# The second layer's helper work taken off GpSimd and given to VectorE and ScalarE, weight factors prepared in other steps

**Trace summary.** One profiled execution on the slowest core, in us unless ns is written; L12 is line 12 of the kernel. 1 busy time (PEld: TensorE's weight loads), 2 busy tenths in 40 slices (PEclk: granted clock), 3 DMA queues, 4 the chain that ended last, 5 costly groups with the idle time before them and its releaser, 6 DMA issues.

```text
span 951.5 us, 17695 instructions
## 1 busy us (share of the span) xinstructions
PE 897.8 (94%) x6633; PEld 884.9 (93%) x6633; DVE 641.1 (67%) x1163; ACT 438.8 (46%) x1086; POOL 630.4 (66%) x545
## 2 busy tenths in 40 slices
PE   9999999999999999999987999999876679999998
PEld 8999999999999999999986999899876679999998
DVE  6677339375573664745558865757456899999993
ACT  6766434535345453353443555546554533334430
POOL 7886469697695776956535564636444677878772
PEclk9999999999999999999998999999987989999999
DMA  7665542632525235230032332422532524443441
GB/s 196 188 190 137 116 124 67 144 94 78 127 50 124 73 80 126 68 95 2 22 115 66 93 149 100 166 100 104 184 111 90 171 88 134 133 152 121 136 127 45
DMA packets 115125, 106.75 MB, mean 112 GB/s; under 512 B 40544, under 2 KB 97888, under 8 KB 115040
## 3 DMA queue, kind: packets, MB, share of 16 engines
q1 hardware_dynamic: 114880, 105.47, 38.4%
q10 hardware_dynamic: 160, 0.15, 0.0%
HBM read 71.63 MB, written 33.95 MB: 111 GB/s over the span
## 4 chain that ended last, share of the span: by engine, by line
PE 72%; DVE 10%; issue 5%; POOL 5%; DMA 3%; SPq 2%; ACT 2%; DVEq 0%; POOLq 0%
PE pY L1103 17%; PE pH L1098 15%; PE pY L1227 9%; PE pY L1200 6%; PE pH L1227 4%; PE pS L913 3%; PE pO L1227 3%; PE pH L1200 3%; PE pS L1227 3%; PE pO L1200 2%; POOL g_hl L495 2%; DMA w_fourth<-w_out 2%; PE pS L1200 1%; PE pS L916 1%; PE pH L1064 1%
## 5 line engine op out<-in xcount | busy, mean ns | idle before, releaser
L1103 PE MATMUL pY<-g_hl,w_hl 128*128 128x288 f32 x1536 | 236.9, 300 | 1.3 <-POOL g_hl L495 1.3
L1098 PE MATMUL pH<-x_hl,w_hl 128*128 128x288 f32 x1428 | 216.1, 300 | 9.4 <-DVE act L1708 9.4
L1103 PEld LDWEIGHTS pY<-g_hl,w_hl 128*128 128x128 f32 x1536 | 212.9, 190 | 3.1 <-POOL g_hl L495 2.1
L1098 PEld LDWEIGHTS pH<-x_hl,w_hl 128*128 128x128 f32 x1428 | 199.0, 191 | 11.0 <-DVE act L1708 11.0
L495 POOL TENSOR_TENSOR g_hl<-act,g_hl 128x288 fp32r<-128x288 f32 x128 | 106.5, 832 | 130.0 <-ACT g_hl L1262 130.0
L1227 PE MATMUL pY<-w_hl,g_hl 128*128 128x256 f32 x720 | 99.0, 286 | 11.5 <-POOL g_hl L495 6.1
L1200 PE MATMUL pY<-x_hl,w_hl 128*128 128x384 f32 x456 | 92.0, 346 | 18.3 <-DVE g_odd L1993 9.9
L1708 DVE SCALAR_TENSOR_TENSOR act<-act,pH 128x288 f32<-128x288 f32 x128 | 57.3, 448 | 74.1 <-ACT act L1316 72.8
L1227 PEld LDWEIGHTS pY<-w_hl,g_hl 128*128 128x128 f32 x720 | 92.4, 194 | 12.0 <-issue 12.0
L1262 ACT ACTIVATE g_hl<-act 128x288 fp32r<-128x288 f32 x128 | 56.8, 444 | 99.3 <-DVE act L1708 99.2
L1200 PEld LDWEIGHTS pY<-x_hl,w_hl 128*128 128x128 f32 x456 | 82.3, 194 | 21.3 <-DVE g_odd L1993 11.1
(11 more groups left out here) (232 smaller groups left out, 1764.5 us busy)
## 6 DMA issues: line engine op xcount, KB each, us to landing
g_loaded<-g_scratch SPq DMA_DIRECT2D x36, 512.0 KB, 3.8
vd_f<-vp SPq DMA_DIRECT2D x64, 144.0 KB
g_scratch<-g_even SPq DMA_DIRECT2D x24, 384.0 KB, 2.7
g_scratch<-g_odd SPq DMA_DIRECT2D x24, 384.0 KB, 2.3
qk_f<-qk SPq DMA_DIRECT2D x31, 292.0 KB, 3.5
v_loc<-vp SPq DMA_DIRECT2D x24, 240.0 KB, 5.2
score_bands<-act SPq DMA_DIRECT2D x42, 114.8 KB, 2.5
x_scratch<-y_sb SPq DMA_DIRECT2D x8, 576.0 KB, 3.5
```

The lines of the kernel that those rows point to most:

```text
L1098: last = pe.matmul(pH[:, f % 2, 0:T1], w_in(wp, f)[:, c, :], x1[:, par, mp, c, :], start=c + n == 0, stop=c == C - 1 and n == 2)
L1103: last = pe.matmul(pY[:, c, 0:T1], w_out(wp, f)[:, c * P:(c + 1) * P], g_hl[:, f % RING, mp, 0:T1], start=f + n == 0, stop=f == NF - 1 and ...
```

**Timings so far.**

- time, median of 3 runs: 952.06 us (949.1 to 952.47)
- profiled execution, time / span: 953.32 us / 951.5 us
- PE busy: 897.8 us (94%)
- DVE busy: 641.1 us (67%)
- ACT busy: 438.8 us (46%)
- POOL busy: 630.4 us (66%)
- granted TensorE clock, mean over the span: 0.977

**Reference program.**

```python
def _moe_ref(x, w_in, w_out):          # first layer, 2304 tokens, 512 -> 2048 -> 512
    h = x @ w_in
    g = h * (1.0 / (1.0 + np.exp(-h)))
    return (g @ w_out).astype(np.float32)

def _moe2_ref(x, w_in, w_out, s, b):   # second layer, same sizes
    h = x @ w_in
    r = np.maximum(h, 0.0)
    g = s * (r * r) + b
    return (g @ w_out).astype(np.float32)
```

**Change tried.** In the second layer and in the last tile of the first, all low parts are made on VectorE. The even block is squared on VectorE by one instruction that also applies the maximum with zero, and scaled on ScalarE; the odd block is squared on ScalarE and scaled on VectorE. GpSimd has nothing to do there. Three weight factors are prepared in the last tile of the first layer where six were, the other five in up steps 0 to 4. For the down product, weights 8 to 12 are summed in steps 18 to 22 after the step's other sums rather than ahead of them, with low parts one step later; 13, 14 and 15 come between the first down groups. Token factors are made in other places of a step. DMA issues are reordered to match, stores use one semaphore per buffer, the order of the down groups is written as a list (its order is as before), and the output sums of a tile are placed ahead of the fourth group's preparation.

The diff, cut to its core (semaphore declarations and renamed waits are left out):

```diff
-X_LOW_VE, X_LOW_GP = [0, 1, 3, 5], [2, 4, 6]
 
 DORDER = [1, 2, 6, 5, 3, 7, 4]
 E_RING, O_RING = 3, 2
@@ -162,19 +161,27 @@
 GSLOTS = 4
 
 
-
-X_SUMS_F, X_HIGH_F = {1: (0, 1), 2: (2, 3)}, {3: (0, 1), 4: (2, 3), 5: (4,), 6: (5,), 7: (6,)}
-X_LOW_VE_F, X_LOW_GP_F = {4: 0, 6: 1, 8: 3, 11: 5}, {5: 2, 7: 4, 9: 6}
-W_SUMS_F = {5: 0, 7: 1, 9: 2, 10: 3, 12: 4, 14: 5}
-W_LOW_F = {6: 0, 8: 1, 10: 2, 11: 3, 13: 4, 15: 5}
-W_STEP = {0: 6, 1: 7, 18: 8, 19: 9, 20: 10, 21: 11, 22: 12, 23: 13}
+DOWN = [(m, j) for m in range(ND) for j in range(NG)]
+
+
+
+X_SUMS_F, X_HIGH_F = {3: (0,), 4: (1, 2), 5: (3,)}, {3: (1,), 4: (0, 3), 5: (2, 4), 6: (5,), 8: (6,)}
+X_LOW_F = {5: 0, 6: 1, 7: 2, 11: 3, 14: 4, 15: 5}
+W_HIGH_F, W_SUMS_F, W_LOW_F = {7: 0, 9: 1, 12: 2}, {7: 0, 9: 1, 12: 2}, {8: 0, 10: 1, 13: 2}
+
+W_SUMS_AT = {(i - 3, "c"): i for i in range(3, PAIRS)}
+W_SUMS_AT.update({(i + 10, "c"): i for i in range(PAIRS, PAIRS + 5)})
+W_RAW_HIGH_AT = {(i - 3, "d"): i for i in range(3, PAIRS)}
+W_RAW_HIGH_AT.update({(i + 10, "c"): i for i in range(PAIRS, PAIRS + 5)})
+W_SUM_HIGH_AT = {(n, "d"): i for (n, _), i in W_SUMS_AT.items()}
+W_RAW_LOW_AT = {(n + 1, "b"): i for (n, _), i in W_SUMS_AT.items()}
+W_SUM_LOW_AT = {(n + 1, "c"): i for (n, _), i in W_SUMS_AT.items()}
 
 W_OVER = [((i + 1) * SEVEN * 4 * P - 1) // (16 * P) for i in range(PAIRS)]
 
-X_SUMS_AT = {-5: 0, -4: 1, -3: 2, -2: 3}
+X_SUMS_AT = {(-3, "b"): 0, (-3, "c"): 1, (-2, "b"): 2, (-2, "c"): 3}
 X_HIGH_AT = {(-2, "d"): (0,), (-1, "b"): (1,), (-1, "c"): (2, 3), (-1, "d"): (4,), (0, "b"): (5,), (0, "c"): (6,)}
-X_LOW_VE_AT = {(-1, "a"): 0, (-1, "d"): 1, (0, "a"): 3, (0, "d"): 5}
-X_LOW_GP_AT = {(-1, "b"): 2, (0, "a"): 4, (0, "b"): 6}
+X_LOW_AT = {(-1, "b"): (0,), (-1, "c"): (1, 2), (0, "b"): (3,), (0, "c"): (4, 5), (1, "b"): (6,)}
...
                 load_first_x2()
                 store_x2(N1 - 2)
-                for k in range(PAIRS):
+                for k in range(PAIRS - 2):
                     load_factors(k)
                 store_x2(N1 - 1)
-                for n in range(STEPS + 2):
+                load_factors(PAIRS - 2)
+                for n in range(STEPS):
                     if n == 1:
                         load_x2(1)
-                    if n in [t * PAIRS + 1 for t in range(1, NU - 1)]:
+                    if n == 2:
+                        load_factors(PAIRS - 1)
+                    if n in [t * PAIRS + 2 for t in range(1, NU - 1)]:
                         load_x2(n // PAIRS + 1)
-                    if n in W_STEP and W_STEP[n] >= PAIRS:
-                        load_factors(W_STEP[n])
-                    if n == STEPS - PAIRS + 2:
+                    if 0 <= n - 2:
+                        store_odd(n - 2)
+                    if 0 <= n - 1:
+                        store_even(n - 1)
+                    if n == STEPS - PAIRS + 1:
                         load_group(0)
+                    if n > STEPS - PAIRS:
+                        load_factors(n - 1 - STEPS + 2 * PAIRS)
+                    if n == STEPS - 2:
                         load_group(1)
-                    if n == STEPS:
-                        load_factors(2 * PAIRS - 2)
-                        load_factors(2 * PAIRS - 1)
-                        load_group(2)
-                    if n == STEPS + 1:
-                        load_group(3)
-                    if 0 <= n - 2 < STEPS:
-                        store_odd(n - 2)
-                    if 0 <= n - 1 < STEPS:
-                        store_even(n - 1)
+                load_group(2)
+                store_even(STEPS - 1)
+                store_odd(STEPS - 2)
+                load_group(3)
+                store_odd(STEPS - 1)
+                load_factors(2 * PAIRS - 1)
                 for g in range(4, GROUPS2):
...
                     if r in (4, 5, 6, 7):
-                        sc.wait_ge(x2_summed, 4 * t + 4)
+                        sc.wait_ge(x2_summed, 4 * t + {5: 1, 7: 2, 6: 3, 4: 4}[r])
                     elif t == 0:
-                        sc.wait_ge(first_x_loaded, 64)
+                        sc.wait_ge(first_x_loaded[0 if r == 1 else 1], 32)
                     else:
                         sc.wait_ge(x_tile_loaded, 16 * t)
                     if t >= 2 and k == 0:
                         sc.wait_ge(p4_done, PAIRS * (t - 1))
                     elif t and k:
-                        used, value = {1: (p5_done, 0), 2: (p2_done, 0), 3: (p2_done, 0), 4: (p4_done, -1),
-                                       5: (p6_done, 0), 6: (p7_done, 0)}[k]
-                        sc.wait_ge(used, PAIRS * t + value)
+                        used = {1: p5_done, 2: p1_done, 3: p2_done, 4: p3_done, 5: p6_done, 6: p7_done}[k]
+                        sc.wait_ge(used, PAIRS * t)
                     copy(xs[:, x_slot(t, k), 0], x_factor(t, k)).then_inc(x2_high, 1)
...
+                def square_odd(n):
+                    sc.wait_ge(c22_relu, n + 1)
+                    sc.wait_ge(c21_relu, n + 1)
+                    sc.activation(odd(n), odd(n), ACT.Square).then_inc(odd_squared, 1)
+
                 def up_step(n):
 
                     own, behind = n < STEPS, 1 <= n <= STEPS
-                    by_scalar = n - 1 >= STEPS - PAIRS
-                    job = W_STEP.get(n)
 
                     def factors(place):
                         for t, at in from_next(n):
                             for k in X_HIGH_AT.get((at, place), ()):
                                 x_high2(t, k)
+                        if (n, place) in W_RAW_HIGH_AT:
+                            w_raw_high(W_RAW_HIGH_AT[n, place])
+                        if (n, place) in W_SUM_HIGH_AT:
+                            w_sum_high(W_SUM_HIGH_AT[n, place])
 
                     if own:
                         keep_p5(n)
+                        factors("b")
                         keep_p1(n)
                     if n == 0:
                         y_out1(N1 - 1)
                     if behind:
-                        relu_even(n - 1)
-                    factors("b")
-                    if job is not None:
-                        w_raw_high(job)
-                    if behind:
+                        scale_even(n - 1)
                         relu_c22(n - 1)
                     factors("c")
-                    if job is not None:
-                        w_sum_high(job)
                     if own:
                         keep_p53(n)
-                    if behind and by_scalar:
-                        scale_even(n - 1)
                     if behind:
                         relu_c21(n - 1)
+                        square_odd(n - 1)
                     factors("d")
-                    if n == STEPS - 4:
-                        g_raw_high(0)
-                        g_sum_high(0)
 
                 sc.wait_ge(sb_loaded, 32)
                 for n in range(STEPS):
                     up_step(n)
-                g_raw_high(1)
+                    if n == STEPS - PAIRS + 1:
+                        g_raw_high(0)
+                        g_sum_high(0)
+                    if n == STEPS - 1:
+                        g_raw_high(1)
+                g_sum_high(1)
                 up_step(STEPS)
-                g_sum_high(1)
-                w_raw_high(2 * PAIRS - 2)
-                w_sum_high(2 * PAIRS - 2)
-                g_raw_high(2)
-                g_sum_high(2)
-                w_raw_high(2 * PAIRS - 1)
-                w_sum_high(2 * PAIRS - 1)
-                for g in range(3, GROUPS2):
+                for g in range(2, GROUPS2):
+                    if g in (3, 4):
+                        w_raw_high(2 * PAIRS - 3 + (g - 3))
+                        w_sum_high(2 * PAIRS - 3 + (g - 3))
+                    if g == 4:
+                        w_raw_high(2 * PAIRS - 1)
+                        w_sum_high(2 * PAIRS - 1)
                     g_raw_high(g)
                     g_sum_high(g)
...
+                def w_low_raw(k):
+                    i = pair_of(k)
+                    ve.wait_ge(w2_raw_high, k + 1)
+                    ve.wait_ge(w2_summed, 4 * k + 4)
+                    split_lo(ve, wc[i][:, 0:3, 1], wc_f[i][:, 0:3, 1], wc[i][:, 0:3, 0], w2_raw_low)
+
+                def g_low_last(t, f):
+                    ve.wait_ge(L[0].ghi, t * NF + f + 1)
+                    split_lo(ve, g_hl[:, f % RING, 1, 0:T1], L[0].act[:, f % RING, 0:T1], g_hl[:, f % RING, 0, 0:T1],
+                             L[0].g_split)
+
                 for f in range(NF):
                     gate1(N1 - 1, f)
                     for k in X_SUMS_F.get(f, ()):
                         x_sums2(0, k)
-                    if f in X_LOW_VE_F:
-                        x_low2(0, X_LOW_VE_F[f])
-                    if f in W_LOW_F:
-                        w_low_sums(W_LOW_F[f])
                     if f in W_SUMS_F:
                         w_sums(W_SUMS_F[f])
+                    if f in X_LOW_F:
+                        x_low2(0, X_LOW_F[f])
```

(199 more changed lines are left out.)

66 lines of the change are left out of this document (18 added, 48 removed).

**Forecast.** The prediction took TensorE to set the time. Gains of 29 us in the last six up steps, 5 in earlier ones and about 5 at the first down groups made 39, 913 us; plus 3 for hitches, 916 us, range 903 to 936.

**After the run.** The edit saved 6.0% of the run time.

The changed kernel takes 894.35 us (four runs, 893.7 to 894.78) against 951.79 us for the kernel before: a ratio of 0.940, 95% interval 0.938 to 0.942, or 57.4 us less. The profiled run has a span of 892.9 us, against 951.5.

The account below looks back on a forecast made before the run.

Parts of the forecast that it names:

- the first half of the mechanism: VectorE in the last up steps and first down groups: weight sums stretched by GpSimd running beside it, ahead of sums releasing TensorE.
- the long sums: VectorE weight sums between 680 and 780 us: 1.20 and 2.02 us where the same sum elsewhere takes 0.41.
- The step that failed: The summed gain of 39 us: last six up steps 29, earlier up steps 5, first down groups about 5.
- 29 us for the last six: Last six up steps: from 72 us to 43, a gain of about 29 us.
- 5 for the earlier ones: Earlier up steps: 5 us gained from small waits.
- The forecast gave 5 us: First down groups: about 5 us gained; the down stretch where TensorE is already unbroken gains nothing.
- Its strongest case against itself: Down groups: VectorE's 4.7 us proves over 5.0, pace 6.2 us a group, 43 us more, about 958 us; 0.07 for slower.
- The expected wait for the late down weights: First down groups: 8 to 10 us of waiting for weights 13 to 15 remain.
- its 374 matmuls from 680 to 780 us: Last up steps and first down groups: about 240 up and 134 down matmuls, 57 us of work spread over 100.
- its terms for a weight pair: VectorE in an up step: four sums at 0.35, low parts at 0.95 and 1.2, given as 3.7 us.
- The allowance of 3 us for new hitches: Whole kernel: 3 us allowed for new hitches, taking the forecast from 913 to 916 us.

**Why the prediction was wrong.**

**The main cause of the outcome.** The change took 57.4 us off, and most of it because it emptied GpSimd and so ended the waits that GpSimd's instructions cause in VectorE. While GpSimd executes, VectorE's instructions with two SBUF operands wait: the 128x256 sum takes 0.42 us alone and up to 2.07 us beside GpSimd. Three times show that GpSimd's work sets the time, and the places of the weight work do not: the changed kernel with unneeded work put on GpSimd, in all its places, took 956.8 us, slower than the kernel before (952.7 beside it); with GpSimd idle and the weight work put back nearly in its old places it took 897.0 us, against 894.4 for the change as made; the kernel before with GpSimd's work kept and only the weight work moved took 942.2 us. How the gain divides between VectorE's waits and the moves that came along with emptying GpSimd is shown only in part (see the end of this section).

The Trainium skill, page "SBUF — State Buffer", section "SBUF: two separate sides", says that VectorE and GpSimd take a shared pair of ports as a lock for a whole instruction, VectorE when it runs in a two-port mode or has two SBUF inputs, the latter only against a GpSimd instruction that reads SBUF. The traces agree: the wait follows the length of GpSimd's instruction (a 128x256 sum took 0.83 us beside 256-element instructions that read SBUF and 1.26 beside 512-element ones), and sums with one PSUM operand stayed at 0.43 and 0.55 us.

**The direction and the first half of the mechanism were right.** The forecast laid the long sums to GpSimd and counted 0.35 us of VectorE's time for each once it was idle; four in a row then took 1.52 us.

**The step that failed: the sum had no term for the last tile of the first layer.** The stretch from 500 to 560 us stood in the table with 52.14 of 60 us busy and a clock of 0.91, and the forecast left it at zero, without a reason. It gave 17.9 us. The signs were the same as in the last up steps: a 5.33 us wait of VectorE for a DMA ahead of the token sums, weight sums of 1 to 2 us each between two gates, and 9.4 us of waits of TensorE for gates, with matmuls slowed behind the longest ones (twelve took 3.25 us in place of 1.85). The tile's gain has sources that overlap: with only the weight work moved, GpSimd still working, it gave 11.6 us; with everything as changed but unneeded work on GpSimd, 15.0; with GpSimd emptied and the token sums moved but all six weight pairs kept in the tile, 15.8; moving the token sums alone gave 2.9 us in one trace and nothing measurable in the time. Either fewer sums or short ones let the gates come in time.

**The up steps were right in size, in part by luck.** The forecast gave 29 us for the last six (72 to 43 us) and 5 for the earlier ones; they gave 28.8 (74.8 to 46.0) and 4.6. But it explained the 29 by two things at once, short sums and sums placed behind those that release TensorE, and the second was not needed: with GpSimd idle, going back nearly to the old places cost 0.5 us in all up steps. With GpSimd working, the new places alone took 10.8 us off the last six, yet left the up steps at 216.3 us, because the first eight took three weight pairs over from the tile before and became 12.7 us longer. Four sums that take 5.6 us in place of 1.5 delay somebody wherever they stand in a 7.2 us step.

It also left out a path. VectorE's waits for the weight loads (22.4 us in six before the change, none after) came from SyncE's list, where each load stood behind two stores, and the odd block's store waited for a scaling at the end of VectorE's step. The change moved this scaling near the head. One of these waits, of 6.07 us, kept TensorE waiting 3.54 us in a step in which each weight sum took 0.42 us, so short sums alone would not have closed that hole.

**The down groups.** The forecast gave 5 us, and 7.3 came. Its strongest case against itself, that VectorE would need over 5.0 us for a down group and then set a pace of 6.2, did not come: VectorE was busy 18.65 us in 20 us, four groups, with TensorE unbroken. The low parts were a little dearer than forecast (0.69, 0.42 and 1.23 us for 512, 256 and 1024 elements, where it had 0.95 and 1.15 us in all). With GpSimd kept busy that pace broke (39.8 us more behind the up steps), so the danger that was named was real, and the idle GpSimd averted it. The expected wait for the late down weights came too, 5.3 us, in place of 8 to 10.

**Small slips of the forecast** change nothing: its 374 matmuls from 680 to 780 us count some twice (366 start there, 236 up and 130 down), and its terms for a weight pair add up to 3.55 us, not 3.7.

**The allowance of 3 us for new hitches** had no counterpart in the up steps: TensorE's waits inside them are 2.0 us in all.

Together: 34 + 5 - 3 = 36 us forecast, 17.9 + 33.4 + 7.3 = 58.6 us found between the two traces. The failed term makes 17.9 of the missing 22.6 us.

**What stays open.** In the up steps unneeded work on GpSimd brought back 17.0 us with 256-element instructions and 22.3 us with 512-element ones, of the 35.2 us between the changed kernel and the one that had the new weight places and GpSimd's real work. In the last six steps it brought back 9.5 and 13.1 of 28.8 us. The real instructions have up to 768 elements and take up to 2.86 us, so longer waits may be the rest. Not ruled out are the odd block's earlier scaling with the earlier weight loads, late results of GpSimd itself, and the even block's scaling on ScalarE in all steps: no run has any of these by itself.

**What to carry to other kernels.**

Work that is "offloaded" to GpSimd is not free for VectorE: before splitting elementwise work between them, compare VectorE's time for one shape with GpSimd silent and with it busy, in the same trace. If the short durations make all of it fit on VectorE within TensorE's step, take GpSimd out of that stage altogether; if GpSimd has to work, give VectorE the instructions that read PSUM and keep GpSimd's instructions short. Where a load comes late, look in the list of the engine that issues it: a store ahead of it may be waiting for the very engine that needs the load. When a mechanism has been found in one stretch, go through every other stretch in which the busy share or the clock dips and give each a term in the sum.

**What the runs showed of the hardware.**

- VectorE's wait is set by the other's instruction. A 128x256 sum takes 0.42 us alone. Beside a run of 256-element instructions of GpSimd each took 0.83 us, beside 512-element ones 1.26 us, and the two engines took turns: four sums in a row beside GpSimd's real work took 2.07, 1.50, 1.68 and 0.43 us.
- A one-input instruction can be held up as well: scaling 128x768 elements from SBUF to SBUF took 0.67 us at the median and 2.20 us at the longest in the kernel before. The Trainium skill counts such an instruction among those that take the shared ports when it runs in a two-port mode (same page, section "Who interferes with whom"). The 0.67 us, against 0.95 for a two-input instruction of that size, speaks for a faster mode.
- GpSimd loses too: its 128x768 low part took 1.81 us while VectorE was idle, and up to 2.83 us beside VectorE; a 128x768 square took 1.47 us where it was not held up. VectorE needs 0.95 us for either with GpSimd idle.
- The kernel before spread over 5 us between runs (949.0 to 954.1), the changed one over 1.1 us (893.7 to 894.8).
